# GpSimd's weight splits spread over a step, the w_out casts and one normalization moved to ScalarE, copies at other places

### What does this kernel compute?

```python
def attention(q, k, v, mem_k, mem_v):      # B=4, H=8, S=768, D=64, all f32
    for c in range(S // 32):               # chunks of 32 queries, each with its window of keys
        k_full = concat(mem_k, k[c*32-16 : c*32+40])
        v_full = concat(mem_v, v[c*32-16 : c*32+40])
        s = q_c @ k_full.T / 8
        a = exp(s - max(s)); a = a / (sum(a) + 1e-9)
        out_c = a @ v_full
x = attention(...)                         # becomes 3072 tokens x 512
h = x @ w_in                               # 512 x 2048
x = (s * relu(h)**2 + b) @ w_out           # 2048 x 512
h = x @ w_in2
return (h * sigmoid(1.702 * h)) @ w_out2
```

### Which lines change?

GpSimd no longer casts w_out: ScalarE casts block f + 1 at place 12 of step f, right after `nonlinear`, and GpSimd's subtraction waits for that cast. GpSimd's split of w_out now stands at place 12 of a step instead of at its start. ScalarE normalizes the first steady query tile (`FIRST`), one half before step 2 and the other at place 12 of step 2. Copies of results move from place 0 to place 3 of step 2 in tiles 1 and 2, and x's low parts for the next stage from place 8 to place 14 in tile 2. The added conditions on `exp`, `mask_and_max` and `invert` leave out nothing: those calls of `FIRST` stand before the loop already.

```diff
--- before.py
+++ after.py
@@ -608,9 +608,6 @@
 
             def split_w_out(f):
                 raw = w_raw[:, w_slot(f), 1, :]
-                if f >= EARLY:
-                    pool.wait_ge(w_out_loaded[w_slot(f)], 16 * w_turn(f))
-                    nc.gpsimd.tensor_copy(wout_hi(f), raw).then_inc(w_hi_out, 1)
                 pool.wait_ge(w_hi_out, f + 1)
                 nc.gpsimd.tensor_tensor(wout_lo(f), raw, wout_hi(f).bitcast(F32), ALU.subtract).then_inc(w_out_ready, 1)
 
@@ -674,17 +671,17 @@
             split_w_in(2)
             for mm in range(M0):
                 for f in range(NF):
-                    if mm == 0 and f + EARLY < NF:
-                        split_w_in(f + EARLY)
-                    if mm == 0 and f + CAST < NF:
-                        split_w_out(f + CAST)
                     for pos in range(24 * (NF * mm + f), 24 * (NF * mm + f + 1)):
+                        if pos % 24 == 0 and mm == 0 and f + EARLY < NF:
+                            split_w_in(f + EARLY)
+                        if pos % 24 == 12 and mm == 0 and f + CAST < NF:
+                            split_w_out(f + CAST)
                         for half in range(2):
                             n = job_at(pos - 22 - 10 * half)
-                            if there(n):
+                            if there(n) and n > FIRST:
                                 normalize(n, half)
                     if mm == M0 - 1:
-                        if f == 10:
+                        if f == 11:
                             sum_x2(0)
                         if f == 12:
                             sum_rows(0)
@@ -1026,6 +1023,13 @@
                                      bias=exp_bias[:, n % 2, h:h + 1], accum_out=total[:, n % 2, h:h + 1]
                                      ).then_inc(exp_done, 1)
 
+            def normalize(n, half):
+                act.wait_ge(inv_ready, 2 * nth(n) - 1 + half)
+                for h in range(4 * half, 4 * half + 4):
+                    last = nc.scalar.activation(probs[:, n % 2, h, :], probs[:, n % 2, h, :], ACT.Copy,
+                                                scale=inv_total[:, n % 2, h:h + 1])
+                last.then_inc(probs_ready, 1)
+
             def copy_x_hi(n):
                 act.wait_ge(attended, nth(n))
                 x = bank_x[:, 0:HP * QT].rearrange("p (k t) -> p k t", k=HP)
@@ -1208,16 +1212,21 @@
             for h in range(4, 8):
                 exp(FIRST, h)
             split_w_out_hi(2)
+            normalize(FIRST, 0)
             act.wait_ge(table_loaded, 1)
             for mm in range(M0):
                 for f in range(2 if mm == 0 else 0, NF):
                     step = NF * mm + f
-                    if f == LAG and mm:
-                        copy_result(mm - 1, 0)
-                        copy_result(mm - 1, 2)
                     for place in range(24):
+                        if step == 2 and place == 12:
+                            normalize(FIRST, 1)
+                        if place == 3 and f == LAG and mm:
+                            copy_result(mm - 1, 0)
+                            copy_result(mm - 1, 2)
                         if place == 12:
                             nonlinear(mm, f)
+                            if mm == 0 and f + 1 < NF:
+                                split_w_out_hi(f + 1)
                         attention_at(24 * step + place)
                         if place == 0:
                             split_g_hi((step - 1) // NF, (step - 1) % NF)
@@ -1360,14 +1369,14 @@
                     copy_pT(n - 1, 0)
                 for hp, late in enumerate((6, 8, 13, 16)):
                     n = job_at(place - late)
-                    if there(n):
+                    if there(n) and n > FIRST:
                         mask_and_max(n, hp)
                 n = job_at(place - 18)
                 if there(n - 1):
                     copy_pT(n - 1, 1)
                 for half in range(2):
                     n = job_at(place - 20 - 10 * half)
-                    if there(n):
+                    if there(n) and (half or n > FIRST):
                         invert(n, half)
 
             def gate(mm, f):
@@ -1529,12 +1538,13 @@
                 for f in range(2 if mm == 0 else 0, NF):
                     step = NF * mm + f
                     for place in range(24):
-                        if place == 0 and f == LAG and mm:
+                        if place == 3 and f == LAG and mm:
                             copy_result(mm - 1, 1)
                             copy_result(mm - 1, 3)
                         attention_at(24 * step + place)
                         if place == 8:
                             split_g_lo((step - 1) // NF, (step - 1) % NF)
+                        if place == 14:
                             if mm == M0 - 1:
                                 if f in X2_STEPS:
                                     split_x2_lo(0, X2_STEPS[f])
```

### What does the profiler show before the change?

The page is one execution under the profiler, slowest core; times in us unless marked ns, Lnnn a source line. Parts: engine busy times, 40 slices in busy tenths (PEclk is TensorE's granted clock), DMA queues, the critical chain, the costliest instruction groups (busy, mean ns, idle before and its releaser), DMA issues.

```text
span 1154.4 us, 18184 instructions
## 1 busy us (share of the span) xinstructions
PE 1135.4 (98%) x6314; PEld 977.1 (85%) x6314; DVE 858.3 (74%) x1694; ACT 611.6 (53%) x1369; POOL 422.4 (37%) x379
## 2 busy tenths in 40 slices
PE   8799999999999999999999999999999999999998
PEld 5698989999988888888888888888888888888887
DVE  6577665666688888958889687979578887677663
ACT  5466666666644444744457454447444465444352
POOL 3778422222254463034550244620245511344300
PEclk9899999999999999999999999999999999999999
DMA  8776434455323422425224234224243233312231
GB/s 153 149 167 163 100 94 89 92 155 124 83 69 101 142 73 74 147 71 176 77 74 135 83 108 146 73 73 146 73 147 96 87 112 108 98 62 62 72 119 64
DMA packets 188658, 122.30 MB, mean 106 GB/s; under 512 B 107671, under 2 KB 160407, under 8 KB 188567
## 3 DMA queue, kind: packets, MB, share of 16 engines
q1 hardware_dynamic: 187344, 120.91, 37.7%
q10 hardware_dynamic: 1223, 0.23, 0.1%
HBM read 104.60 MB, written 16.52 MB: 105 GB/s over the span
## 4 chain that ended last, share of the span: by engine, by line
PE 92%; POOL 2%; DVE 2%; ACT 1%; DMA 1%; issue 1%; SPq 1%; ACTq 0%; DVEq 0%; POOLq 0%
PE psum L915 32%; PE psum L873 23%; PE psum L875 22%; PE psum L849 7%; PE psum L788 2%; PE psum L811 2%; PE psum L801 2%; PE psum L779 1%; PE psum L778 1%; POOL weights L615 1%; DMA arena_raw<-in_mem_k_dram 1%; PE psum L717 1%; DMA result<-in_moe_w_in_dram 0%; POOL weights L607 0%; ACT weights L1116 0%
## 5 line engine op out<-in xcount | busy, mean ns | idle before, releaser
L915 PE MATMUL psum<-weights 128*128 128x512 f32 (+1 forms) x1680 | 419.4, 385 | 0.2 <-ACT ffn L1060 0.2
L915 PEld LDWEIGHTS psum<-weights 128*128 128x128 f32 x1680 | 315.1, 188 | 59.2 <-ACT ffn L1060 0.5
L1421 DVE TENSOR_TENSOR arena_raw<-psum,arena_raw 128x512 f32<-128x512 f32 (+1 forms) x200 | 135.2, 676 | 99.9 <-PE psum L915 97.4
L875 PE MATMUL psum<-g_hi,weights 128*128 128x384 f32 (+1 forms) x640 | 181.4, 361 | 0.0
L627 POOL TENSOR_TENSOR arena_raw<-arena_raw 128x256 f32<-128x256 f32 x40 | 33.6, 840 | 385.2 <-DMA arena_raw<-in_moe_w_in_dram 229.2
L875 PEld LDWEIGHTS psum<-g_hi,weights 128*128 128x128 f32 x640 | 115.1, 188 | 9.7
L849 PE MATMUL psum<-arena,weights 128*128 128x384 f32 x576 | 121.9, 348 | 0.0
L658 POOL TENSOR_TENSOR arena_raw<-arena_raw,ffn 96x512 f32<-96x512 f32 x56 | 65.9, 1178 | 148.2 <-DVE ffn L1335 148.2
L620 POOL TENSOR_TENSOR weights<-arena_raw,weights 128x512 fp32r<-128x512 f32 x60 | 86.3, 1452 | 89.1 <-ACT weights L1091 89.0
L873 PE MATMUL psum<-weights,g_hi 128*128 128x512 f32 x384 | 118.2, 389 | 0.0
L875 PE MATMUL psum<-g_lo,weights 128*128 128x384 f32 (+1 forms) x320 | 113.4, 354 | 0.0
(11 more groups left out here) (124 smaller groups left out, 1969.6 us busy)
## 6 DMA issues: line engine op xcount, KB each, us to landing
arena_raw<-in_moe_w_out_dram SPq DMA_DIRECT2D x160, 256.0 KB, 4.0
arena_raw<-in_moe_w_in_dram SPq DMA_DIRECT2D x80, 256.0 KB, 3.1
arena_raw<-in_k_dram SPq DMA_DIRECT2D x31, 240.0 KB
arena_raw<-in_v_dram SPq DMA_DIRECT2D x30, 240.0 KB
arena_raw<-x_scratch SPq DMA_DIRECT2D x3, 2048.0 KB, 10.1
arena_raw<-in_q_dram SPq DMA_DIRECT2D x31, 192.0 KB
out_dram<-result SPq DMA_DIRECT2D x5, 1024.0 KB, 5.1
result<-in_moe_w_in_dram SPq DMA_DIRECT2D x16, 256.0 KB, 4.1
```

The costliest lines, as they stand in the source:

```text
L875: last = nc.tensor.matmul(acc[c][:, 0:n], w[:, piece], g, start=start, stop=stop)
L915: last = nc.tensor.matmul(bank_of[bank][:, 0:width(i)], w[:, k * P:(k + 1) * P], x[:, k, :], start=(k + t == 0), stop=(k == 1 and t == 2))
L1421: return nc.vector.tensor_tensor(to[:, 0:w], bank_of[bank][:, 0:w], other[:, 0:w], ALU.add)
```

### How long did it take before?

| what | value |
|---|---|
| median of three runs | 1155.91 us |
| profiled execution: its own time, its span | 1156.27 us, 1154.4 us |
| busy PE, DVE, ACT, POOL | 98%, 74%, 53%, 37% |
| PE busy in 30 to 50 us, of 20.00 | 15.30 us |
| PE busy in 50 to 80 us, of 30.00, granted clock | 27.14 us, 0.89 |
| PE busy in 80 to 120 us, of 40.00, granted clock | 38.95 us, 1.00 |
| PE busy in 120 to 180 us, of 60.00 | 58.93 us |
| POOL cast of w_in, L605, 30 to 180 us | x14, mean 687 ns |
| POOL cast of w_out, L613, 30 to 180 us | x13, mean 764 ns |
| waits of TensorE for VectorE's copies (L1339), 180 to 520 us | 2.0 us in 2 waits |

### What was predicted before the run?

TensorE was taken to bound the touched stage, losing time in waits for the probabilities and the lower clock after them. 18.5 us lost against about 8.5 us gained, 10 us net, gave 1166 us, with 1158 to 1173 for 8 times in 10.

### Faster or slower?

The kernel now needs 1.6% more time.

The changed kernel takes 1174.09 us (median of four runs, 1173.12 to 1176.22) against 1155.85 us before (median of four, now with one more than the three given above): ratio 1.016, 95% interval 1.0143 to 1.0178. It is 18.2 us slower. The prediction had the direction, but 10 us, and 1174.09 lies above its range.

What follows compares the result with a forecast made beforehand.

Steps and rivals of the forecast that it cites:

- 18.5 us of new waits for GpSimd: TensorE's waits for GpSimd's late normalizations: 13 us over four query tiles plus 5.5 us over three between.
- 8.5 us of gains: Most of the opening's TensorE waits removed, 2 us of clock back there, some 2 us from later result copies.
- The main cause, GpSimd a step ahead of ScalarE: GpSimd's w_out subtraction stands a step before ScalarE's cast, delaying normalizations behind it; slower by over 0.2%: chance 0.83.
- The size of the waits: Second half 3.2 us late in steps 4, 7, 10, 13; 1.8 us, three times, for the tiles between.
- a remark on the range's upper part: The upper part of 1158 to 1173 us is for a clock that falls after the new waits.
- The opening: GpSimd waits of 4.8 us before 54 us go, 2 us of clock back, ScalarE's 2.1 us wait grows about 1 us.
- The copies: Later result copies should save some 2 us of TensorE's waits for VectorE.

### Why the prediction got the direction and missed the size

The prediction summed 18.5 us of new waits for GpSimd against 8.5 us of gains, 10 us net, and gave 1166 us. The kernel took 1174.09 us, 18.2 us more than the 1155.85 before. The direction and its mechanism were right. The step that failed is the price of the new waits: they were counted at their length alone, and the half clock that came with four of them, 7 to 9 us, was put at nothing.

**The main cause, GpSimd a step ahead of ScalarE: right.** The change lets ScalarE cast w_out block f + 1 at place 12 of step f, while GpSimd subtracts block f + 2 there, so GpSimd waits a step for a cast, and the normalizations of the attention stand behind it in its program. With the subtraction alone put one step later the kernel took 1149.7 us, 24.4 us less than the changed kernel and 5.6 us less than the kernel before as it ran beside it; TensorE's seven waits for the normalization, 16.0 us, were gone, and so were the four stretches of half clock. With the cast alone given back to GpSimd it took 1149.4 us. So the ordering costs 24.4 us, more than the whole difference, and neither the casts on ScalarE nor splits in the middle of a step cost anything that shows.

**The size of the waits: nearly right.** Predicted were four of 3.2 and three of 1.8 us, measured four of 3.00 and three of 1.32. (The terms given for the long ones, 65.05 + 0.61 + 1.28 + 1.05, add up to 68.0 and not 68.2, which makes 3.0 us.) In the short ones the first half ended 0.15 us before TensorE came for it (74.96 against 75.11 us), and from there to the end of the second half GpSimd took 2.9 us, not 3.1.

**The clock after the new waits: the step that failed.** The prediction used the fall of the clock in the opening as a gain and left it out of the cost of the new waits; it stood only in a remark on the range's upper part. But the same trace, at half clock from 49.9 to 56.7 us after waits of 2.12 and 1.97 us, made it likely that new waits of 3 us would do it again. (The prediction had that fall follow the wait of 2.86 us as well; it began before that wait.) At each of the four new waits the clock fell, and TensorE worked at half clock for 3.4, 3.4, 5.8 and 6.0 us. With three idle matmuls in each of these waits, which left their ends where they were, the clock stayed at 1.00 there and the kernel took 1165.3 us. Two of its four runs, at 1167.05 us on average, have a mean granted clock of 0.997 and not 1.000, which fits a fall in the opening such as the changed kernel has; against these the four stretches cost 7.0 us at the median, and in the profiled execution, the slowest of the changed kernel, 8.8. The Trainium skill describes the pattern in TensorE: Matmul & The Clock Gate, section HAM oscillation — how this bites in real kernels: a wait in each round of a loop cools the array each time and the next batch starts at the low rate. The trace agrees for the four waits of 3.00 us, except that at the second the clock fell only 1.2 us after the work had restarted; the three of 1.32 us did not do it.

**The opening: oversized.** Predicted was a gain of about 5.8 us there: 4.8 us of waits gone, 2 us of clock back, 1 us of longer wait for ScalarE's copy of q and k. Measured between the same matmuls of step 4 it was 3.15 us (61.88 to 58.73 us), 0.5 us of it from before this wait. Both waits for GpSimd went, but the one for ScalarE grew from 2.12 to 3.44 us, since ScalarE now normalizes ahead of that copy (L1029 is its normalization, L1017 the copy; in the kernel before the copy started at 42.88):

```profile
42.07 1.28 ACT L1029 ACTIVATE arena_raw<-arena_raw,ffn 96x128 f32<-96x128 f32 x4 [0.50 <-DVE ffn L1344]
...
43.75 0.95 ACT L1017 ACTIVATE arena_raw<-psum 128x448 f32<-128x448 f32 x2
```

The clock fell in this wait, so the 2 us were not given back; TensorE now has work through nearly the whole stretch at half clock, where before it stood still for 2.86 us of it, and by the sum of these figures the clock costs about 0.8 us more here than before. Filling this wait with three idle matmuls, in the kernel with the later subtraction, took 2.9 us off (1149.7 to 1146.85 us).

**The copies: the size about right, by luck.** The prediction took 2 us from TensorE's two waits for VectorE between 180 and 520 us (0.63 and 1.36 us). Neither stands behind a result copy. The one that does is a third, of 1.05 us at 156.38 us, before that window. The first two lines are VectorE's result copies and its low part of x in the kernel before, the last is the wait that stayed in the changed one:

```profile
154.84 1.02 DVE L1497 COPY result<-psum 128x384 f32<-128x384 f32 x2 [1.71 <-PE psum L875]
...
303.34 1.15 DVE L1412 TENSOR_TENSOR weights<-arena_raw,weights 128x960 fp32r<-128x960 f32 x1
...
344.45 0.55 PE L798 MATMUL psum<-ident,arena_raw 96*128 96x96 f32 x4 [1.36 <-DVE arena_raw L1348]
```

The waits of 1.05 and 0.63 us went, that of 1.36 us stayed: 1.7 us.

Put together, the profiled executions, 20.0 us apart, can be followed from matmul to matmul: at the seven waits TensorE falls back by 16.9 us (the 16.0 and a little at each restart) and in the four stretches of half clock by 9.0; the opening gives 3.15, the wait of 1.05 us near 115 us that the change also removed 1.05, and the copies 1.6. In the median execution, 2.1 us faster at a granted clock of 0.990 against 0.988, the share of the clock is some 2 us smaller. Without it 11 us are left, 1167 us, close to the forecast of 1166 us, and that is partly luck: the new waits had been priced 1.6 us too dear and the opening's gain 2.7 us too large, which nearly cancel. (The predicted gains also add up to 8.9 us, not 8.5.) The gains of the opening and of the copies are read from the traces; no run changed one of them alone.

### What carries over to other kernels?

When a producer is moved to another engine, compare the step index at which each side stands in its own program, not only the semaphore: a consumer written a step ahead of its producer turns from an early worker into a barrier for everything behind it. Price a new wait on TensorE twice, once for its length and once for the clock after it; here the second was about half as large as the first (7 to 9 us beside 16.0). A useful probe is to fill a wait with idle matmuls shorter than the wait: what the time then falls by is the clock's share, as long as executions are compared whose clock is alike elsewhere.

### What did the runs show of the hardware that was not expected?

- Whether the clock falls after a wait near 3 us differs between executions: after the opening's wait of 3.4 to 3.5 us it was halved in the profiles of the changed kernel, of the variants at 1149 to 1150 us and of that with six idle matmuls, and after 3.33 us it stayed at 1.00 in that of the kernel with three idle matmuls in the later waits. Runs of that kernel then differ by over 3 us (1163.5 us at a mean granted clock of 1.000, 1167.3 us at 0.997).
- A wait of 3 us isn't needed for it: in the kernel before the clock fell at 49.9 us, after waits of 2.12 and 1.97 us that lay 3 us apart. And four equal waits of 3.00 us did not cost the same: the stretches that followed delayed TensorE by 1.7, 1.7, 2.8 and 2.7 us.
- An f32 matmul of 128x512 shows as two records and lasts 0.88 us at full clock (six in 5.31 us), against about 0.20 us each for the kernel's matmuls of 384 columns on fp32r operands (nine in 1.84 us).
